# A two-layer mixture of experts after linear attention: the possibly empty tiles placed between the others

### What does this kernel compute?

```python
# attention: softmax(q) @ (softmax(k).T @ v), 8 batches x 8 heads x 576 x 64  -> x [4608, 512]
# first mixture (soft): 32 slots, each through its expert, mixed back          -> x [4608, 512]
logits = x @ w_gate                       # [N, 8]
e_idx = np.argmax(logits, axis=1)
...                                       # gate_w: softmax value of the chosen expert
eom = 1.0 / (1.0 + np.exp(-(x @ w_output_gate)))
for e in range(E):
    mask = e_idx == e
    h = np.maximum(x[mask] @ w1[e], 0.0)  # [tokens of e, 1024]
    ye = h @ w2[e]                        # [tokens of e, 512]
    out[mask] = gate_w[mask, None] * eom[mask, e, None] * ye
```

### What was edited?

The 43 tiles are visited by *place*. Place p holds tile `5*g + i` for `g, i = divmod(p, 6)` and i < 5, and the unsure tile `36 + g` for i = 5. So one unsure tile stands behind each five sure ones, and the last place, 42, holds the sure tile 35. Places of `c_rows`, `c_stack`, `h_hi`, `h_lo` and the gathers' semaphores are three deep now; `y_out` and the `c` buffers move into `ring`, which holds only weights used before. PE has one loop of six places a lap (six laps) and a straight copy for the last seven. Around the unsure place its rows are turned in the middle of a neighbour's `second`, and the numbers of the experts to come are read there too. The guard now stands separately around the unsure tile's hidden and its second.

```diff
+        def tile_at(p):
+            g, i = divmod(p, 6)
+            return NT + g if i == 5 else 5 * g + i
...
-            for t in range(8):
-                if t >= 4:
-                    pool.wait_ge(c_rows_ready, t - 3)
-                gather(t)
+            def gather(p):
+                t = tile_at(p)
+                if p >= 3:
+                    pool.wait_ge(c_rows_ready, p - 2)
...
+            for p in range(8):
+                gather(p)
...
-                        act.wait_ge(y_done, t - 1)
+                        act.wait_ge(y_done, p - 2)
...
+            for p in (0, 1, 2):
+                take(p, tile_at(p), p, 16)
             turn(0, 0)
             turn(1, 1)
-            low(0, 0)
-            low(1, 1)
-            take(2, 0, 2, 16)
-            turn(2, 0)
-            take(3, 1, 3, 16)
-            turn(3, 1)
-            take(4, 0, 0, 32)
-            finish(0, 0, None)
+            turn(2, 2)
+            take(3, tile_at(3), 0, 32)
+            turn(3, 0)
+            take(4, tile_at(4), 1, 32)
+            low(0, 0, 0)
+            low(1, 1, 1)
...
+            def step(p):
+                if p % 6 != 5 and p + 4 < TILES:
+                    turn(p + 4, (p + 4) % 3)
+                if p % 6 != 5 and p + 5 < TILES:
+                    take(p + 5, tile_at(p + 5), (p + 5) % 3, 16 * ((p + 5) // 3 + 1))
+                if p + 2 < TILES:
+                    low(p + 2, p % 2, (p + 2) % 3)
+                if p % 6 == 4 and p + 5 < TILES:
+                    turn(p + 5, (p + 5) % 3)
+                if p % 6 == 4 and p + 6 < TILES:
+                    take(p + 6, tile_at(p + 6), (p + 6) % 3, 16 * ((p + 6) // 3 + 1))
+                finish(p, tile_at(p), p % 2, p // 2 if p >= 2 else None)
...
+            for p in (0, 1):
+                turn(p + 4, p + 1)
+                ready(p)
+                hidden(p, p + 2 if p == 0 else 0, first[2] if p == 0 else expert_of(tile_at(p + 2)))
+                second(p, p, first[p]).then_inc(y_done, 1)
...
+                turn_on(6)
+                ev = expert_of(tile(4))
+                ready(place(2))
+                hidden(0, 1, ev)
+                ev = expert_of(tile(2))
+                pe.wait_ge(y_scaled, place(1))
+                second(0, 2, ev, FIRST)
+                over = past_of(unsure)
+                second(0, 2, ev, REST).then_inc(y_done, 1)
+                turn_on(7)
+                ready(place(3))
+                unsure_hidden(unsure, 1, 2, over)
+                ev = expert_of(tile(3))
+                pe.wait_ge(y_scaled, place(2))
+                second(1, 0, ev).then_inc(y_done, 1)
+                turn_on(8)
+                ev = expert_of(tile(6))
+                ready(place(4))
+                hidden(0, 0, ev)
+                ev = expert_of(tile(4))
+                pe.wait_ge(y_scaled, place(3))
+                second(0, 1, ev, FIRST)
+                turn_on(9)
+                after = {i: expert_of(tile(i)) for i in (6, 7, 8) if i < last}
+                second(0, 1, ev, REST).then_inc(y_done, 1)
+                ready(place(5), 7 < last)
+                if 7 < last:
+                    hidden(1, 1, after[7])
+                pe.wait_ge(y_scaled, place(4))
+                unsure_second(unsure, 1, 2, over)
+                turn_on(10)
+                ready(place(6), 8 < last)
+                if 8 < last:
+                    hidden(0, 2, after[8])
+                pe.wait_ge(y_scaled, place(5))
+                second(0, 0, after[6]).then_inc(y_done, 1)
+                if 7 < last:
+                    turn_on(11)
+                    ev = expert_of(tile(9))
+                    ready(place(7))
+                    hidden(1, 0, ev)
+                    pe.wait_ge(y_scaled, place(6))
+                    second(1, 1, after[7]).then_inc(y_done, 1)
+
+            with pe.Fori(0, TILES // 6 - 1) as h:
+                six(lambda i: h * 6 + i, lambda i: h * 5 + (i if i < 5 else i - 1), h + NT)
+            g = TILES // 6 - 1
+            six(lambda i: 6 * g + i, lambda i: 5 * g + (i if i < 5 else i - 1), g + NT, 7)
```

More of the change, by code:

```diff
@@ L307, in vision_block_kernel @@
         table_written = sem("table_written")
-        gathered = [sem(f"gathered{n}") for n in range(4)]
+        gathered = [sem(f"gathered{n}") for n in range(3)]
         rows_cleared = sem("rows_cleared")
@@ L581, in _ @@
             pool.wait_ge(rows_cleared, 1)
-            for t in range(8):
-                if t >= 4:
-                    pool.wait_ge(c_rows_ready, t - 3)
-                gather(t)
[L586 to L590, removed]
+            for p in range(8):
+                gather(p)
+            for p in range(TILES):
+                store(p, p % 2)
+                if p + 8 < TILES:
+                    gather(p + 8)
         @block.scalar
@@ L891, in _, with relu @@
             g_hi(7)
-            def relu(t, n, reused):
+            def relu(p, n, m, reused):
                 for b in (0, 1):
-                    act.wait_ge(h_done, 2 * t + (b + 1))
+                    act.wait_ge(h_done, 2 * p + (b + 1))
                     if reused and b == 0:
-                        act.wait_ge(y_done, t - 1)
[L898 to L905, removed]
+                        act.wait_ge(y_done, p - 2)
+                    act.activation(h_hi[m][:, b * 512:(b + 1) * 512], psum[2 * n + b], ACT.Relu).then_inc(h_hi_ready, 1)
+            for p in (0, 1, 2):
+                relu(p, p % 2, p, False)
+            with act.Fori(0, (TILES - 7) // 6) as h:
+                for i in range(3, 9):
+                    relu(6 * h + i, i % 2, i % 3, True)
+            for p in range(TILES - 4, TILES):
+                relu(p, p % 2, p % 3, True)
         @block.vector
@@ L1337, in _, with take, turn, low @@
             dve.wait_ge(g_split, E)
-            def take(t, n, m, count):
+            def take(p, t, m, count):
                 dve.wait_ge(gathered[m], count)
                 src = srt16[:, ds(t, 1), 0:2 * NS].to_broadcast([P, 2, 2 * NS])
[L1343 to L1349, removed]
+                dve.tensor_copy(c_rows[:, m, :].rearrange("p (a s) -> p a s", a=2), src).then_inc(c_rows_ready, 1)
+            def turn(p, m):
+                dve.wait_ge(cs_done, p + 1)
+                dve.tensor_copy(c_stack[:, m, :], psum[7][:, 0:P // 2].bitcast(F16)).then_inc(cs_copied, 1)
+            def low(p, n, m):
                 for b in (0, 1):
-                    dve.wait_ge(h_hi_ready, 2 * t + (b + 1))
+                    dve.wait_ge(h_hi_ready, 2 * p + (b + 1))
                     part = slice(b * 512, b * 512 + 512)
-                    dve.scalar_tensor_tensor(h_lo[n][:, part], psum[2 * n + b], 0.0, h_hi[n][:, part],
+                    dve.scalar_tensor_tensor(h_lo[m][:, part], psum[2 * n + b], 0.0, h_hi[m][:, part],
                                              ALU.max, ALU.subtract).then_inc(h_lo_ready, 1)
-            def finish(t, n, stored):
+            def finish(p, t, n, stored):
                 ev = dve.value_load(tile_e[0:1, ds(t, 1)], min_val=0, max_val=E - 1)
-                dve.wait_ge(y_done, t + 1)
+                dve.wait_ge(y_done, p + 1)
                 if stored is not None:
@@ L1362, in finish @@
                                   ALU.mult, ALU.mult).then_inc(y_scaled, 1)
-            take(0, 0, 0, 16)
-            take(1, 1, 1, 16)
+            for p in (0, 1, 2):
+                take(p, tile_at(p), p, 16)
             turn(0, 0)
             turn(1, 1)
-            low(0, 0)
-            low(1, 1)
-            take(2, 0, 2, 16)
-            turn(2, 0)
-            take(3, 1, 3, 16)
-            turn(3, 1)
-            take(4, 0, 0, 32)
-            finish(0, 0, None)
[L1377 to L1393, removed]
+            turn(2, 2)
+            take(3, tile_at(3), 0, 32)
@@ new lines, in _ @@
+            for p in range(6):
+                step(p)
+            with dve.Fori(1, TILES // 6 - 1) as h:
+                for i in range(6):
+                    if i < 5:
+                        turn(6 * h + (i + 4), (i + 4) % 3)
+                        take(6 * h + (i + 5), 5 * h + (i + 4) if i else h + NT, (i + 5) % 3, 32 * h + 16 * ((i + 5) // 3 + 1))
+                    low(6 * h + (i + 2), i % 2, (i + 2) % 3)
+                    if i == 4:
+                        turn(6 * h + (i + 5), (i + 5) % 3)
+                        take(6 * h + (i + 6), 5 * h + (i + 5), (i + 6) % 3, 32 * h + 16 * ((i + 6) // 3 + 1))
+                    finish(6 * h + i, 5 * h + i if i < 5 else h + NT, i % 2, 3 * h + i // 2)
@@ L1395, in _ @@
+            for p in range(TILES - 7, TILES):
+                step(p)
         @block.tensor
@@ L1815, in hidden, with second, constant, past_of @@
                                   g_pair[:, ds(ev, 1), j * P:(j + 1) * P].rearrange("p o f -> p (o f)"),
-                                  c_stack[:, n, :], start=True, stop=True)
-                    if early and j % 4 == 3:
```

(52 more changed lines are left out.)

32 lines of the change are left out of this document (14 added, 18 removed).

### What did one profiled run look like?

The page is one execution under the profiler, slowest core; times in us unless marked ns, Lnnn a source line. Parts: engine busy times, 40 slices in busy tenths (PEclk is TensorE's granted clock), DMA queues, the critical chain, the costliest instruction groups (busy, mean ns, idle before and its releaser), DMA issues.

```text
span 541.2 us, 12532 instructions
## 1 busy us (share of the span) xinstructions
PE 430.0 (79%) x4530; PEld 254.1 (47%) x4531; DVE 296.4 (55%) x515; ACT 221.3 (41%) x328; POOL 228.2 (42%) x145
## 2 busy tenths in 40 slices
PE   1579899998687443584798699999999999999920
PEld 0557677777454432461223344554544545445410
DVE  5897989961364823378486534343343433433472
ACT  0466767764227699475533211121211211212140
POOL 2565666632010969874400524334333343333342
PEclk9999999998888778758899899999999999999975
DMA  9898997799699999998592001111111111111110
GB/s 299 319 350 333 352 329 264 290 392 354 218 390 368 394 398 346 367 371 337 183 385 100 8 24 49 56 41 61 43 41 62 41 52 51 41 59 39 39 40 1
DMA packets 44999, 106.76 MB, mean 197 GB/s; under 512 B 4704, under 2 KB 5792, under 8 KB 44960
## 3 DMA queue, kind: packets, MB, share of 16 engines
q1 hardware_dynamic: 38032, 95.43, 47.8%
q0 software_dynamic: 4816, 10.06, 5.8%
q10 hardware_dynamic: 2112, 0.71, 0.6%
HBM read 96.25 MB, written 11.88 MB: 200 GB/s over the span
## 4 chain that ended last, share of the span: by engine, by line
PE 60%; DMA 13%; DVE 10%; ACT 5%; issue 5%; POOL 5%; SPq 0%; POOLq 0%; DVEq 0%; ACTq 0%
PE banks L1827 34%; DMA big<-in_q 5%; PE banks L1426 5%; DMA big<-in_moe_w 4%; PE banks L1814 4%; PE banks L1679 2%; PE banks L1460 2%; POOL big L552 2%; DMA ring<-in_moe_w 2%; ACT big L716 2%; PE banks L1503 2%; POOL big L520 2%; PE banks L1623 1%; PE banks L1475 1%; PE banks L1693 1%
## 5 line engine op out<-in xcount | busy, mean ns | idle before, releaser
L1827 PE MATMUL banks<-big,work 128*128 x864 | 192.4, 379 | 0.5 <-issue 0.5
L1827 PEld LDWEIGHTS banks<-big,work 128*128 128x128 f16 x864 | 83.0, 98 | 94.4 <-issue 0.9
L898 ACT ACTIVATE work<-banks 128x512 f16<-128x512 f32 x86 | 46.7, 595 | 180.6 <-PE banks L1827 163.4
L1361 DVE TENSOR_SCALAR work<-banks,tok,unscale 128x512 f32<-128x512 f32 x43 | 34.8, 808 | 124.5 <-PE banks L1827 119.1
L576 POOL DMA_INDIRECT out<-work,token_of x43 | 43.5, 1012 | 129.6 <-DVE split_ct L1343 115.4
L569 POOL DMA_INDIRECT tok<-token_rows,token_of x43 | 43.9, 1021 | 41.5 <-DVE token_of L1245 24.7
L1353 DVE SCALAR_TENSOR_TENSOR work<-banks,work 128x512 f16<-128x512 f32 x86 | 55.0, 681 | 0.3 <-issue 0.3
L1426 PE MATMUL banks<-big 64*64 64x128 f32 x1152 | 39.6, 287 | 10.2 <-ACT big L602 6.0
L520 POOL TENSOR_TENSOR big<-big 128x1152 f32<-128x1152 f32 x16 | 33.6, 2117 | 29.5 <-DVE big L958 29.5
L513 POOL TENSOR_TENSOR big<-big 128x2304 f32<-128x2304 f32 x8 | 32.4, 4051 | 26.9 <-DVE big L939 26.9
L1426 PEld LDWEIGHTS banks<-big 64*64 64x64 f32 x1152 | 34.9, 142 | 14.7 <-issue 7.6
(11 more groups left out here) (224 smaller groups left out, 643.2 us busy)
## 6 DMA issues: line engine op xcount, KB each, us to landing
ring<-in_moe_w SPq DMA_DIRECT2D x20, 1024.0 KB, 8.5
big<-in_moe_w SPq DMA_DIRECT2D x9, 2048.0 KB, 11.9
big<-in_moe_w SPq DMA_DIRECT2D x10, 1024.0 KB, 12.9
big<-in_k SPq DMA_DIRECT2D x8, 1152.0 KB, 5.6
big<-in_q SPq DMA_DIRECT2D x8, 1152.0 KB, 12.4
big<-in_v SPq DMA_DIRECT2D x8, 1152.0 KB, 9.5
ring<-in_moe_w SPq DMA_DIRECT2D x4, 2048.0 KB, 14.6
kvg<-in_moe_w SPq DMA_DIRECT2D x4, 1024.0 KB, 7.0
```

What stands on the lines that cost most here:

```text
L898: act.activation(h_hi[n][:, b * 512:(b + 1) * 512], psum[2 * n + b], ACT.Relu).then_inc(h_hi_ready, 1)
L1361: dve.tensor_scalar(y_out[n], psum[4 + n], srt[:, ds(t, 1), NS], unscale[:, ds(ev, 1)], ALU.mult, ALU.mult).then_inc(y_scaled, 1)
L1827: last = pe.matmul(psum[4 + n], h[n][:, j * P:(j + 1) * P], w_pair[:, ds(ev, 1), w, j, :].rearrange("p o n -> p (o n)"), start=j == 0 and ...
```

### What were the times without the change?

| | |
|---|---|
| runs | 544.11, 545.75, 546.28 us; median 545.75 us |
| the profiled execution's own time | 542.99 us |
| its span in the profile | 541.2 us |
| PE busy / DVE / ACT / POOL | 430.0 / 296.4 / 221.3 / 228.2 us |
| the tile stage | from 304 us to the end of the span |
| granted PE clock in the tile stage | 1.00 of full from 310 us to 520 us |

### What was expected?

PE was taken as the bound in sure tiles, with a serial DVE chain for empty tiles at the end. Span 527.3 us plus 8.5 of growth gave 535.8; the profiled execution 537.6, the median 540.4 us, range 534.5 to 547.0.

### Faster or slower?

Change in run time: -1.3%.

The changed kernel took 537.63 us (median of 4 runs, 537.06 to 539.39) against 544.93 us for the kernel before (4 runs, 543.02 to 546.28): ratio 0.9868, 95% interval 0.9827 to 0.9908, so 1.3% faster. 540.4 us and a gain of 5.4 us were forecast; the measured gain is 7.3 us, between 5.0 and 9.4 by the interval. Further runs of the kernel before, made beside the experiments, have medians of 543.98 (7 runs) and 543.8 us (11 runs); against these the gain would be 6.2 to 6.4 us.

A forecast was written before the change was run, and what follows sets the result against it.

The forecast's parts named there:

- (a): Rival at the register loads: they overlap, only the wait for finish counts, gaps 4.4 instead of 9.8, 535.0 us; chance 0.27.
- What bounds and what the end is worth: PE bounds the sure tiles; with a sure last place the span ends 4.76 + 6.2 us behind the last second.
- PE's stream: Growth of PE's work and gaps up to the last second: +0.2 - 0.9 + 9.8 - 0.6 = 8.5 us.
- Register loads: Three loads at 0.65 us each in place 4's second leave a PE gap of 0.55 us, bounds 0 and 1.15.
- The empty place: Gap before place 6's second, from finish wait and late sequencer: 0.85 us; 1.4 in the last group.
- The start: First tiles: first copy 1.3 us later, but the stall before the second tile goes; -0.6 us, bounds +1.3 and -1.2.
- (b): Rival: an empty place amid the others costs what it did at the end, 7 x 2.0, 544.6 us; chance 0.18.
- (c): Rival: a fetch of instructions at PE's jumps back; chance 0.10.
- Sum: Growth 8.5 us on 527.3 gives a span of 535.8 against 541.2; median 540.4 us.

The follow-up runs named there:

- e1: Changed kernel with place 4's three register loads spread: tile 6's dropped, tile 7's moved into place 3's second; 534.87 us, ratio 0.9818 to the kernel before.
- e4: Changed kernel with the three register loads in the middle of place 4's second done twice; 558.71 us in a single run.
- e6: On e3, PE's loop of six laps of six places written as three laps of twelve; 528.56 us in a single run.
- e7: Kernel before with the empty unsure tiles 36 to 42 left out altogether; 527.65 us, ratio 0.9702 to the kernel before.
- e2: Changed kernel with the output taking turns in three PSUM banks instead of two; 537.76 us, ratio 0.9884 to the kernel before.
- e3: Changed kernel with the edits of both e1 and e2; 532.57 us, ratio 0.9777 to the kernel before.
- e5: On e3, DVE takes place 2 behind the copies of turns 0 and 1 instead of ahead; 533.19 us, ratio 0.9779 to the kernel before.

### Why was the prediction right?

The whole time alone would not carry this: 537.63 us lies 0.13 inside the lower border of the band of the forecast, and rival (a) had the band below it. What tells the two apart are the gaps in the trace, e1 and e4.

- *What bounds and what the end is worth.* Right, with one term too large. The span ends 10.2 us behind the last second (537.6 - 527.4), not 10.96. I had counted landing and barrier one after the other. In both traces the span ends 8.3 us behind the issue of the last store (541.2 - 532.93 and 537.6 - 529.34), although one store moves no row (0.00 MB) and the other 128 (0.26 MB), and such stores landed in 2.07 and 2.76 us; so the longer landing of a real store is not on the path. The same 8.3 to 8.4 us stand in e1 to e6, and 7.1 in e7. SP's waits at the close of the changed kernel agree: the one for the last store comes first, and the one for PE behind it is 5.4 us instead of 6.0, shorter by about what the landing is longer:

```profile
SPq L51 <- DMA out<-ring,token_of: 5.9, 1, 5.9
SPq L51 <- PEq L51: 5.4, 1, 5.4
```

- *PE's stream.* The last second moved from 217.55 to 226.3 us into the stage: 8.8 us of growth, 8.5 forecast.
- *Register loads.* 0.55 us were forecast for the gap behind the twelfth product, 0.59 measured; e1 shows the cause and e4 the price, 0.75 us a load where I took 0.65. Two errors met here: take of place 9 ended 1.39 us behind the start of the place, as I had read it, the three loads took 2.25 instead of 1.95, and what I had allowed for the turn and the start of a product, 0.26, was 0.09. The product came at 3.73 (429.81 - 426.08) instead of 3.6, and PE ran dry at 3.14 instead of 3.05.
- *The empty place.* 0.85 was forecast, 0.51 measured. The sequencer is ready after 1.44 to 1.52 us (e2), not 1.75, and the finish needs 1.42 (e1): two causes of one length. What was missed is the guard of place 3, 0.20 us for which I had counted nothing; guards and their product are not covered (e3: 0.20 each). The sum per lap, 1.40 against 0.59 + 0.51 + 0.20 = 1.30, hides both errors; that it came so near is luck in part. In the last group 1.4 were forecast and 1.36 measured (522.24 less 515.70 + 5.18).
- *The start.* The step that failed in its sign: -0.6 forecast, +0.14 measured (second tile's second at 19.29 us instead of 19.15). The wait for the third gather came as worked out (hidden 7.56 instead of 6.06), but PE's clock was granted at 0.50 of full from 307.3 to 314.1 us, which I had not priced. In the kernel before it was so too, from 305.8 to 309.2 us, half as long. In e1 and e6, where the clock rose 10.6 and 11.0 us into the stage instead of 13.0, the forecast came out: the first second stands at 12.97 and 12.94 us (311.8 - 298.80 = 13.0 forecast) and the second tile's at 18.66 and 18.63, 0.5 before that of the kernel before. So the longer stretch at half clock is the likely missed term, some 0.7 us; the traces do not show it to be all of it, for in e3 the clock rose 11.4 us into the stage and the first second still stood at 13.64. Why it lasts longer is open: the wait for the third gather does not decide it, since e1 has the same wait, 1.88 us of idle. The clock, in the column behind the busy time: the kernel before, the changed kernel and e1.

```profile
306.00:308.00 2.00, 1.60 (x12) 0.50 0.12 14
308.00:310.00 2.00, 2.00 (x8) 0.71 0.08 8
...
310.00:312.00 2.00, 2.00 (x12) 0.50 0.06 9
312.00:314.00 2.00, 1.63 (x7) 0.50 0.08 8
...
310.00:312.00 2.00, 2.00 (x15) 0.50 0.11 9
312.00:314.00 2.00, 1.53 (x10) 0.95 0.09 8
```

- *The rivals.* (a) is refuted in its premise: loads do not overlap, each cost 0.75 us (e4). (b): an empty place costs 1.3 to 1.4 us in a lap, not 2.0. (c), which has 0.10 in the forecast, put a fetch of instructions at PE's jumps back: no run shows one. The instruction queue q8 moved nothing between 346 and 502 us in the changed kernel (31 packets in all), as in the kernel before from 328 to 520 us (30), and nothing across both jumps back at double the lap (e6, 34 in all).
- *Sum.* The measured terms give 0.2 - 0.9 + 6 x 1.30 + 1.36 + 0.20 (the last group's guard) + 0.14 = 8.8, which is the growth of the trace. Tile stage -5.9 measured, -5.4 forecast. The median's 7.3 is 1.4 more, within its interval; the front's scatter of some us between executions is the likely reason, which was not tested.

### What carries over to other kernels?

Work that is cheap for the bound engine but not for the others belongs amid that engine's full steps, not behind them; here that was worth 5.9 of 16.8 us, and 12.4 with its own new gaps closed. Spread register loads one by one among long products, not several behind a wait: with the lead gone each cost 0.75 us here (e4), and spread out they cost no gap (e1). Where a gap has two causes of nearly one length, as the 1.44 us between place 4 and place 6, removing either alone leaves it (1.42 in e1, 1.52 in e2): look at what would be late next, and remove both.

### What had not been expected

A gap of some 2.8 us of PE was followed by about 3.4 us at half clock in four laps of e4 and left it full in two, at the same place in the program; the half clock began only when PE had worked again for 0.7 to 1.2 us. Gaps of 0.6 to 1.3 us never did that in the changed kernel, whose clock stayed at 1.00 from 322 to 532 us. And the moment at which the tile stage starts differs by 5.6 us (297.5 to 303.1) between executions with the same code ahead of it, which is as much as the runs of one kernel differ (529.01 to 534.25 in e5); a difference below 1% is read better from the stage alone.
